# Weight-block sums of three of four projections moved from GpSimd to VectorE

### What does this kernel compute?

```python
# retention over 4 x 8 heads x 768 tokens gives x: 3072 x 512
h = x @ w_in                                     # 512 -> 2048 ("up")
g = np.where(h >= 1, h, np.where(h <= -1, 0.0, (h + 1) ** 2 / 4))
x = g @ w_out                                    # 2048 -> 512 ("down")
h = (x @ w1) * (x @ w2) @ w3                     # 512 -> 1024 ("up2")
out = h @ w_out2                                 # ("down2", with w3 @ w_out2 folded)
```

### What was edited?

The sums of units 8 to 27 leave GpSimd's stream and come into VectorE's: in the last seven iterations of the up projection, in the down projection, and in the up2 projection, in most places right behind the low part of the unit ahead. The sums of units 0 to 7 stay on GpSimd.

```diff
@@ gpsimd
-            def staged_sums():
...
-                if n == LAST - 6:
-                    staged_sums()
-                if LAST - 6 <= n:
-                    unit_sums(DOWN_UNIT + n - (LAST - 6))
-
-            for unit in range(UP2_UNIT, UNITS):
-                if unit == UP2_UNIT + 1:
-
-                    pool.wait_ge(dn.used, dn.entry(7, BATCH - 1, 2) + 1)
-                elif unit == UP2_UNIT + 2:
-                    pool.wait_ge(dn.used, 4 * len(DOWN))
-                elif UP2_UNIT + 2 < unit < DOWN2_UNIT:
-
-                    pool.wait_ge(up2_done[1], unit - UP2_UNIT - 1)
-                unit_sums(unit)
@@ vector
+            def unit_sums(unit):
+                dve.wait_ge(weights_loaded[unit % 8], 16 * (unit // 8 + 2))
+                steps = 2 * (unit if unit < STAGED_UNIT else unit - 1)
+                s1, s2, s4 = unit_raw(unit, OP[5]), unit_raw(unit, OP[6]), unit_raw(unit, OP[3])
+                a11, a12, a22, a21 = (unit_raw(unit, op) for op in range(4))
+                nc.vector.tensor_tensor(s1, a21, a22, ALU.add).then_inc(unit_step, 1)
+                nc.vector.tensor_tensor(a21, a11, a21, ALU.subtract)
+                dve.wait_ge(unit_step, steps + 1)
+                nc.vector.tensor_tensor(s2, s1, a11, ALU.subtract).then_inc(unit_step, 1)
+                dve.wait_ge(unit_step, steps + 2)
+                nc.vector.tensor_tensor(s4, a12, s2, ALU.subtract).then_inc(unit_summed, 1)
+            def staged_sums():
...
                     add(C12, n)
                     down_low(dn, 1)
                     unit_low(STAGED_UNIT - 2)
+                    unit_sums(STAGED_UNIT - 1)
                     gate(C11, n)
                     down_low(dn, 2)
                     gate(C21, n - 1)
...
                     unit_low(UP_UNIT + 4 + n)
                 if LAST - 5 <= n:
                     unit_low(DOWN_UNIT + n - (LAST - 5))
+                if LAST - 6 <= n:
+                    unit_sums(DOWN_UNIT + n - (LAST - 6))
+                if n == LAST - 6:
+                    staged_sums()
             dve.wait_ge(stage_hi, 1)
             nc.vector.tensor_tensor(weights[:, STAGED_UNIT % 8, LATE_OPS, LO, :], unit_stage[:, LATE_OPS, :],
                                     weights[:, STAGED_UNIT % 8, LATE_OPS, HI, :].bitcast(F32), ALU.subtract
...
                     late_low(LATE_PRODUCTS[(x_no - 6) // 4])
                 if x_no % 4 == 0 and x_no >= 8:
                     down_post(dn, x_no // 4 - 2)
+                if x_no == dn.entry(2, BATCH - 1, 3):
+                    unit_sums(UP2_UNIT)
                 if x_no == 4 * len(DOWN) - 3:
                     unit_low(UP2_UNIT)
+                    unit_sums(UP2_UNIT + 1)
             x1_low(1, 0)
             x1_sum(5, 0)
             x1_sum(6, 0)
...
             add2(C11, 0)
             x1_sum(4, 0)
             x1_low(7, 0)
+            unit_sums(UP2_UNIT + 2)
             for n in range(LAST + 1):
                 b, q = divmod(n, QUADS)
                 leaving = b < BATCH - 1 and q == QUADS - 1
...
                     x1_low(1, b + 1)
                 if n < 6:
                     unit_low(UP2_UNIT + 2 + n)
+                if n < 5:
+                    unit_sums(UP2_UNIT + 3 + n)
+                if LAST - 5 <= n < LAST - 1:
+                    unit_sums(DOWN2_UNIT + n - (LAST - 5))
                 if b < BATCH - 1 and 2 <= q < 6:
                     x1_sum(X_SUMS[q - 2], b + 1)
                 if LAST - 4 <= n < LAST:
```

More of the change, by code:

```diff
@@ L1206, in fold_piece @@
                 nc.vector.tensor_tensor(lo, source, hi.bitcast(F32), ALU.subtract).then_inc(fold_lo, 1)
+            def unit_sums(unit):
[10 more added lines that the diff above has]
+            def staged_sums():
+                dve.wait_ge(weights_loaded[STAGED_UNIT % 8], 16 * (STAGED_UNIT // 8 + 2))
+                a11, a12, a22, a21, s1, s2, s4 = (unit_stage[:, op, :] for op in range(UNIT_OPS))
+                nc.vector.tensor_tensor(s1, a21, a22, ALU.add).then_inc(stage_step, 1)
+                nc.vector.tensor_tensor(a21, a11, a21, ALU.subtract)
+                dve.wait_ge(stage_step, 1)
+                nc.vector.tensor_tensor(s2, s1, a11, ALU.subtract).then_inc(stage_step, 1)
+                dve.wait_ge(stage_step, 2)
+                nc.vector.tensor_tensor(s4, a12, s2, ALU.subtract).then_inc(stage_summed, 1)
             def unit_low(unit):
```

### Where does the old version spend its time?

The page is one execution under the profiler, slowest core; times in us unless marked ns, Lnnn a source line. Parts: engine busy times, 40 slices in busy tenths (PEclk is TensorE's granted clock), DMA queues, the critical chain, the costliest instruction groups (busy, mean ns, idle before and its releaser), DMA issues.

```text
span 970.5 us, 16413 instructions
## 1 busy us (share of the span) xinstructions
PE 952.9 (98%) x6322; PEld 913.6 (94%) x6322; DVE 728.4 (75%) x1011; ACT 520.5 (54%) x836; POOL 132.2 (14%) x140
## 2 busy tenths in 40 slices
PE   8999999999999998999999999999999999999998
PEld 7778989999999998899999999999999999999998
DVE  5688779778868899997769588877455463798874
ACT  4456768668667888644444445544123132444453
POOL 1644100000100343000000021530000003100000
PEclk9999999999999999999999999999999999999999
DMA  9846444653643585344262624531221115445331
GB/s 334 263 145 198 153 161 127 201 170 106 206 158 113 172 273 170 145 139 171 83 227 82 228 82 142 179 111 61 90 90 57 50 58 178 145 163 188 116 137 66
DMA packets 78639, 144.02 MB, mean 148 GB/s; under 512 B 7521, under 2 KB 47201, under 8 KB 78561
## 3 DMA queue, kind: packets, MB, share of 16 engines
q1 hardware_dynamic: 76896, 140.87, 42.7%
q10 hardware_dynamic: 1664, 2.10, 0.6%
HBM read 90.51 MB, written 52.43 MB: 147 GB/s over the span
## 4 chain that ended last, share of the span: by engine, by line
PE 75%; DVE 13%; DMA 5%; ACT 3%; issue 3%; SPq 1%; ACTq 0%; DVEq 0%
PE ps L659 35%; PE ps L725 32%; DMA q_cols<-in_chunks 2%; DVE weights L1217 2%; PE ps L647 2%; PE ps L606 2%; DVE u_buf L1296 2%; DVE g_buf L1299 2%; DVE x_parts L1332 2%; PE ps L634 2%; DMA w_raw<-in_w 2%; DVE x_parts L1274 1%; DVE raw L1315 1%; PE ps L624 1%; PE ps L629 1%
## 5 line engine op out<-in xcount | busy, mean ns | idle before, releaser
L659 PE MATMUL ps<-x_parts,weights 128*128 128x384 f32 x2688 | 480.4, 336 | 5.2 <-DVE g_buf L1285 3.2
L659 PEld LDWEIGHTS ps<-x_parts,weights 128*128 128x128 f32 x2688 | 464.0, 188 | 15.2 <-issue 5.2
L725 PE MATMUL ps<-x_parts,weights 128*128 128x384 f32 x2016 | 352.0, 335 | 3.6 <-DVE x_parts L1332 2.5
L725 PEld LDWEIGHTS ps<-x_parts,weights 128*128 128x128 f32 x2016 | 349.1, 188 | 6.4 <-DVE x_parts L1332 4.2
L928 ACT CAST x_parts<-raw 128x768 fp32r<-128x768 f32 x168 | 139.5, 837 | 165.9 <-PE ps L725 137.5
L1332 DVE TENSOR_TENSOR x_parts<-raw,x_parts 128x768 fp32r<-128x768 f32 x168 | 161.5, 965 | 60.3 <-ACT x_parts L928 60.0
L973 ACT COPY p_buf<-ps 128x384 f32<-128x384 f32 x96 | 46.1, 480 | 144.3 <-PE ps L659 102.8
L1393 DVE TENSOR_TENSOR p_buf<-ps,p_buf 128x384 f32<-128x384 f32 x96 | 53.2, 554 | 82.1 <-PE ps L659 80.6
L1315 DVE TENSOR_TENSOR raw<-raw 128x768 f32<-128x768 f32 x96 | 91.7, 956 | 0.8
L1152 POOL TENSOR_TENSOR raw_regions<-raw_regions 128x256 f32<-128x256 f32 x25 | 24.3, 970 | 453.9 <-DMA raw_regions<-in_w_up 218.7
L899 ACT ACTIVATE u_buf<-g_buf,half 128x384 f32<-128x384 f32 x96 | 58.3, 614 | 40.6 <-DVE g_buf L1285 26.7
(11 more groups left out here) (74 smaller groups left out, 671.1 us busy)
## 6 DMA issues: line engine op xcount, KB each, us to landing
raw<-g_scratch SPq DMA_DIRECT2D x64, 384.0 KB, 4.4
g_scratch<-g_buf SPq DMA_DIRECT2D x96, 192.0 KB, 1.9
k_rows<-in_chunks SPq DMA_DIRECT2D x24, 512.0 KB, 4.9
p_scratch<-p_buf SPq DMA_DIRECT2D x64, 192.0 KB, 1.9
raw<-p_scratch SPq DMA_DIRECT2D x32, 384.0 KB, 6.0
raw_regions<-in_w_up SPq DMA_DIRECT2D x14, 512.0 KB, 4.7
k_cols<-in_chunks SPq DMA_DIRECT2D x24, 256.0 KB, 4.1
q_cols<-in_chunks SPq DMA_DIRECT2D x24, 256.0 KB, 4.2
```

The costliest lines, as they stand in the source:

```text
L659: last = nc.tensor.matmul(ps[:, bank, 0:TB], weights[:, region, op, w, kc * P:(kc + 1) * P], x_parts[:, slot, x, kc * TB:(kc + 1) * TB], s ...
L725: last = nc.tensor.matmul(ps[:, lo + mp, 0:TB], weights[:, region, op, w, mp * P:(mp + 1) * P], x_parts[:, slot, x, jj * TB:(jj + 1) * TB] ...
```

### How fast was the old version?

| What | Before |
|---|---|
| median of 3 runs | 971.65 us (969.57 to 973.06) |
| the profiled execution: its time, its span | 972.26 us, 970.5 us |
| TensorE busy | 952.9 us (98%) |
| VectorE busy | 728.4 us (75%) |
| ScalarE busy | 520.5 us (54%) |
| GpSimd busy | 132.2 us (14%) |
| chain that ended last | PE 75%, DVE 13%, DMA 5% |

### What was predicted before the run?

TensorE was taken to bound the kernel, busy 952.9 of 970.5 us. The sum was 971.65 + 0 (start of down projection) + 1.2 (its end) - 0.3 (fewer GpSimd collisions), about 972.4 us, no change; range 968.8 to 975.4 us.

### What happened to the run time?

New time over old: 1.0067, so slower.

The kernel takes 978.47 us (median of 5 runs, 977.15 to 981.58) where before took 971.65 us (969.57 to 973.31): a ratio of 1.0067 with a 95% interval of 1.0051 to 1.0083, so 0.67% or about 6.5 us slower. (Ratios in this document are estimated over all runs of the two kernels; they differ by less than 0.1% from the quotients of the medians.) The profiled execution of after took 980.53 us (span 978.7 us), 2 us more than the median; differences between the two traces are therefore read wait by wait, not by the spans.

A forecast was written before the change was run, and what follows sets the result against it.

The forecast's parts named there:

- The step that failed: Whole kernel: after 240 us TensorE waits for other engines almost only at the first down projection's two ends; gains only there.
- the strongest way to slower: Start of down projection does not recover 2 us, fourth operand's low part 1 us later, plus stall at 572: about 975.5 us.
- The term for the end of the down projection: VectorE stands still 6.3 us for weights landing at about 569.6 us, delaying TensorE's next operand until 573.0: +1.2 us.
- The term for the start of the down projection: TensorE's 1.58 us wait goes, about 2 us return an iteration later, the 1.39 us wait shrinks: together about 0.
- VectorE's cycle of 7.8 us: Last up projection iterations: without GpSimd gives back about 2.1 us, takes on 1.5, so about 7.2, under TensorE's 7.3.
- What GpSimd gave back: At 613 to 626 us, fewer collisions with GpSimd: -0.3 us.

### Why was the prediction wrong?

The prediction was no change, about 972.4 us and at most 975.4; measured were 978.47 us, slower by 0.67% (interval 0.51% to 0.83%). (Its terms, 971.65 + 0 + 1.2 - 0.3, make 972.55 us; that changes nothing.)

**The main cause, which the sum left out.** In the second up projection five sets of sums, about 1.46 us each, were put into a loop across four engines: VectorE multiplies, the product is stored, ScalarE's copy waits for the store, ScalarE's cast stands behind the copy, VectorE's low part waits for the cast, and behind it come the sums and then the next multiplication. Before, the shortest such turn took 7.36 us, about TensorE's own pace of 7.3 us; after, it took 8.83 us, and TensorE waited for low parts for 4.5 us in all, where it had waited for 0.5 us. With these five sets alone moved, the kernel before became 0.52% slower (interval 0.34% to 0.70%), about 5.1 us. With all sums moved but these five put behind the multiplication, beside the store, the loss was only 0.19% (0.08% to 0.30%) instead of 0.67%; with VectorE's stream as in the kernel after and only ScalarE's cast put ahead of its copy, 0.21% (0.10% to 0.33%).

**The step that failed** is the first: that TensorE waits almost only at the two ends of the first down projection, so that only those places count. For the five sets in the second up projection the sum has no cost at all; moved alone they cost about 5.1 us, of the 6.5 us that all the moves cost together. A place without a wait was taken for a place with slack. The trace of before had the warning: two short waits there, 0.20 and 0.28 us, were ended by a low part, the very operation behind which the sums were to stand. VectorE had idle time in a turn (1.2 us ahead of its operation at 643.24 us), but it lay behind the multiplication, not between the low part and it. The prediction never followed the sums round to the next low part. What it named as the strongest way to slower lay at the ends of the down projection, so that missed too.

**The term for the end of the down projection was right in the main.** There VectorE reaches the first set for the second layer (unit 16) before its weights have landed. Predicted: VectorE stands still for 6.3 us, and TensorE waits 1.2 us. Measured: 6.17 us and 1.13 us. One term was missing: the next set, between a low part and the additions at the end of the down projection, made TensorE wait 0.80 us at 608 us. With both sets moved later these two waits went, and with them 0.20% of the time; the intervals of the two times overlap a little, but the trace shows both waits gone.

**The term for the start of the down projection came out near its size, by another way and partly by luck.** Predicted: TensorE's wait of 1.58 us for an addition of VectorE goes, about 2 us come back an iteration later, the last wait of 1.39 us shrinks a little, together 0. Measured: 1.42 us stayed, 1.05 us came, and 1.39 us shrank to 0.78; all waits of 0.2 us or more up to 420 us make 6.1 us in both traces. The addition did come about 1.6 us earlier, as predicted (at 327.68 instead of 329.31 us). But TensorE waits for a copy of ScalarE as well, and before the change that copy ended just when TensorE went on, at 329.90 us:

```profile
329.44 0.46 ACT L915 COPY g_buf<-ps 128x384 f32<-128x384 f32 x1
```

In the kernel after it came at 330.51 us, behind an activation that waited for a store, for 2.33 us instead of 1.40:

```profile
328.73 0.58 ACT L899 ACTIVATE g_last<-ps,half 128x384 f32<-128x384 f32 x1 [2.33 <-DMA g_scratch<-g_last]
```

How long that wait of TensorE is differs from run to run: in the traces of four more kernels with the same instructions up to there it is 0.81, 0.93, 0.95 and 1.64 us. VectorE's cycle of 7.8 us in the last iterations of the up projection became 7.24 us (338.35 to 345.59 us and on), as predicted (7.2). TensorE is 0.7 us later at 420 us than before, measured from 304 us. The waits explain none of that; 0.6 us of it lie inside 36 products from 331.02 us, which take 6.88 us (before, at 36.76 us for 210, 36 take 6.3 us), and why is open.

**What GpSimd gave back** was real on VectorE, whose busy time rose by 5.4 us for 29 us of new operations. On the path it shows nothing: the sum had 0.3 us for it, and with the second up projection's five sets and the two sets at the end of the down projection moved to better places the kernel takes 1.0001 of before (0.9990 to 1.0012), so there is no net gain above 0.1%, about 1 us, and one of 0.3 us could not be seen.

### What carries over to other kernels?

Before work is put into an engine's stream, follow what waits for the next operations behind it, round through stores and other engines, until it comes back: where a turn of that loop already takes as long as the bounding engine's own turn, additions are paid however idle the engine is on the average. Here the first two of five sets brought TensorE waits of 0.24 and 0.41 us, and each one behind them about 1.3 us of its 1.46. Short waits of the bounding engine, some 0.2 us, ended by the same operation, were the sign of such a loop here. Put the work where the loop waits for something else, here beside the store, and not ahead of the operation that starts the store; and put a wait for a load no earlier in a stream than the load can land.

### What did the runs show of the hardware?

GpSimd and VectorE slow each other in some operations and not in others. Timeline of the kernel before, both engines, and then the last operation in the kernel after:

```profile
373.90 0.72 POOL L1152 TENSOR_TENSOR raw_regions<-raw_regions 128x256 f32<-128x256 f32 x1 [0.71 <-DMA raw_regions<-in_w_dn]
373.93 1.01 DVE L1285 TENSOR_TENSOR g_buf<-ps,g_buf 128x384 f32<-128x384 f32 x2
...
376.82 1.07 POOL L1157 TENSOR_TENSOR raw_regions<-raw_regions 128x256 f32<-128x256 f32 x1
...
377.22 1.09 DVE L1296 SCALAR_TENSOR_TENSOR u_buf<-u_buf 128x384 f32<-128x384 f32 x1
```

```profile
357.96 0.55 DVE L1293 SCALAR_TENSOR_TENSOR u_buf<-u_buf 128x384 f32<-128x384 f32 x1
```

At 377.22 us a VectorE operation with both inputs in the on-chip buffer (SBUF) takes 1.09 us beside GpSimd; in the kernel after, the same operation takes 0.55 us (at 357.96 us). GpSimd suffers as well: its operation beside it takes 1.07 us, and one of the same size takes 0.72 us at 373.90. Beside the one at 373.90 us VectorE ran two additions with one input from the accumulation banks (PSUM) and one from SBUF in 1.01 us, no longer than in the kernel after (1.01 us at 361.01 us). The Trainium skill, "SBUF — State Buffer", section "Who interferes with whom", says that a VectorE instruction with two SBUF inputs contends with a GpSimd instruction that reads SBUF, and that one with at most one SBUF input, outside VectorE's two-port modes, does not; this trace agrees on both, with 1.09 us against 0.55 for the first and 1.01 us for two additions for the second.
